# First two token units in sequence, with the first six weight tiles of block 0 multiplied at half width

### Which function is being tuned?

```python
for t in range(S):      # q, k, v, alpha: (4, 8, 768, 48)
    state = alpha[:, :, t, :, None] * state + einsum('bhd,bhe->bhde', k[:, :, t], v[:, :, t])
    y[:, :, t] = einsum('bhd,bhde->bhe', q[:, :, t], state)
x = y.transpose(0, 2, 1, 3).reshape(3072, 384)
p = domain_probs / (domain_probs.sum(-1, keepdims=True) + 1e-09)
for e in range(4):      # w1 (4, 384, 1024), w2 (4, 1024, 384)
    out += p[:, e:e + 1] * (maximum(x @ w1[e], 0.0) @ w2[e])
h = out @ w_in          # (384, 2048)
y = (h - tanh(h)) @ w_out
```

### Which lines change?

Unit 0 runs its levels and its tail ahead of unit 1's; unit 1's levels go between the steps of unit 0. As soon as unit 0's 256 tokens are in place, the first six weight tiles are multiplied for them alone (`first_half`, `second_half`, jobs 0 to 5), with the rest of unit 1 between the products; then the same six tiles are multiplied for unit 1's tokens (jobs 6 to 11), and tile 6 goes on at full width. The results of the half-width jobs lie in quarter slots of HH, HL and GG. Each unit has its own moves. The low parts of weight tiles 2 and 3 go from VectorE to GpSimd, and the weight tiles are loaded at other places of the order. Two banks more are lent for unit 1's turn and tail. The counts that the engines wait for are shifted to match. Of the diff, the shifted waits and the orders that only follow from them are left out.

```diff
 STEPS = MOVE + 1
+HALF = 6
...
+LATE = (6, 7, 5, 6, 7, 5)
...
         def fill_bank(u, k):
+            if u == 1 and k >= 14:
+                return bank[LATE[k - 14]]
...
+        def half_slot(j):
+            return slice(2 * TB + j % 4 * UT, 2 * TB + j % 4 * UT + UT)
+        def half_tokens(j):
+            return slice(j // HALF * UT, j // HALF * UT + UT)
+        def half_bank(j):
+            return h_bank[j % 2][:, 0:UT]
         def h_slot(g):
...
             sp.dma_start(probs_d, PT[0:E * NTB * TT, :]).then_inc(prob_saved, 16)
+            scored_level(0, 0)
+            load_values(0)
+            scored_level(0, 2)
+            stage(0)
+            scored_level(0, 4)
+            stage(1)
             scored_level(1, 0)
-            load_values(0)
-            scored_level(0, 1)
             load_values(1)
             scored_level(1, 1)
-            stage(0)
-            scored_level(0, 2)
-            stage(1)
-            scored_level(1, 2)
             stage(2)
-            scored_level(0, 3)
-            stage(3)
+            sp.wait_ge(filled[0], filled_at(0, 17))
             sp.wait_ge(prob_saved, 16)
             probs(0)
+            scored_level(1, 2)
+            stage(3)
+            scored_level(1, 3)
+            stage(4)
+            move_first(0)
+            stage(5)
             attention(0, SCORES[1])
             attention(0, SCORES[1] + 1)
             attention(0, TURN + 1)
-            stage(4)
-            stage(5)
-            move_first()
+            sp.wait_ge(filled[1], filled_at(1, 17))
             stage(6)
             stage(7)
             attention(0, ATTEND + 1)
+            for g in range(2):
+                stage(g + RING)
+                save(g)
+            move_first(1)
             for m in range(NTB):
                 for s in range(SLOTS):
                     g = m * SLOTS + s
...
                 last.then_inc(hid, 1)
+            def first_half(j):
+                g = j % HALF
+                weights_in(0, g)
+                if g == 0:
+                    pe.wait_ge(x_low[j // HALF], 3)
+                if j == 0:
+                    pe.wait_ge(stated[0], stated_at(0, states_in(0)))
+                if j >= 2:
+                    pe.wait_ge(scaled, j - 1)
+                order, t = (2, 0, 1), half_tokens(j)
+                for kt in order:
+                    if g == 0:
+                        pe.wait_ge(moved[kt], moved_at(j // HALF))
+                    nc.tensor.matmul(half_bank(j), w1(g, 0, kt), x_part(0, 0, kt)[:, t], start=(kt == order[0]), stop=False)
+                    nc.tensor.matmul(half_bank(j), w1(g, 0, kt), x_part(0, 1, kt)[:, t], start=False, stop=False)
+                    last = nc.tensor.matmul(half_bank(j), w1(g, 1, kt), x_part(0, 0, kt)[:, t], start=False, stop=(kt == order[-1]))
+                last.then_inc(hid, 1)
+            def second_half(j):
+                g, t = j % HALF, half_tokens(j)
+                pe.wait_ge(low, j + 1)
+                for kt in range(KT):
+                    if j == 0 and kt == 2:
+                        emptied(1, 12)
+                    out, c = o_bank[kt][:, t], slice(kt * P, kt * P + P)
+                    nc.tensor.matmul(out, w2(g, 0)[:, c], HH[:, half_slot(j)], start=(j == 0), stop=False)
+                    nc.tensor.matmul(out, w2(g, 1)[:, c], HH[:, half_slot(j)], start=False, stop=False)
+                    last = nc.tensor.matmul(out, w2(g, 0)[:, c], HL[:, half_slot(j)], start=False, stop=False)
+                last.then_inc(used, 1)
             def first(m, s):
                 g = m * SLOTS + s
...
             diagonal(0)
-            paired_scores(0, 0)
+            for level in range(3):
+                paired_scores(0, level)
             diagonal(1)
+            paired_scores(0, 3)
+            paired_scores(0, 4)
             pe.wait_ge(prob_laid, 1)
             paired_scores(1, 0)
-            paired_scores(0, 1)
+            paired_scores(0, 5)
             paired_scores(1, 1)
-            for level in range(2, NL):
-                for u in range(AHEAD):
-                    paired_scores(u, level)
             turn(0, 0)
             turn(0, 1)
+            paired_scores(1, 2)
+            deltas(0)
+            paired_scores(1, 3)
+            attend(0, 0)
+            attend(0, 1)
+            paired_scores(1, 4)
+            paired_scores(1, 5)
+            keep_clock(h_bank[0], 6)
+            first_half(0)
             turn(1, 0)
             turn(1, 1)
-            deltas(0)
+            first_half(1)
+            first_half(2)
             deltas(1)
-            keep_clock(bank[7], 8)
-            attend(0, 0)
-            attend(0, 1)
+            second_half(0)
+            first_half(3)
+            second_half(1)
+            first_half(4)
+            second_half(2)
+            first_half(5)
             attend(1, 0)
             attend(1, 1)
+            second_half(3)
+            second_half(4)
+            second_half(5)
             diagonal(AHEAD)
-            keep_clock(bank[1], 6)
+            for j in range(HALF, 2 * HALF):
+                first_half(j)
+                if j >= HALF + 3:
+                    second_half(j - 3)
             for m in range(NTB):
-                for s in range(SLOTS1):
+                for s in range(HALF if m == 0 else 0, SLOTS1):
+                    if m == 0 and s < HALF + 3:
+                        second_half(HALF + s - 3)
                     first(m, s)
-                    if s >= LEAD:
+                    if s >= (HALF + LEAD if m == 0 else LEAD):
                         for kt in range(KT):
                             last = second(m, s - LEAD, kt)
...
+            def high_half(j):
+                act.wait_ge(scaled, j + 1)
+                if j >= 4:
+                    act.wait_ge(used, j - 3)
+                nc.scalar.activation(HH[:, half_slot(j)], GG[:, half_slot(j)], ACT.Copy).then_inc(high, 1)
...
             act.wait_ge(zeroed, AHEAD)
             swap_totals(0)
-            swap_totals(1)
             carry_last(0)
-            for g in range(LEAD - 1):
-                split_high(g)
+            split_high(0)
             lay(0, 0)
             lay(0, 1)
-            split_high(LEAD - 1)
+            split_high(1)
             join(0)
+            swap_totals(1)
             carry_own(0)
             carry_last(1)
+            split_high(2)
+            high_x(0)
+            move_first(0)
+            split_high(3)
+            high_half(0)
+            split_high(4)
+            high_half(1)
+            split_high(5)
+            high_half(2)
+            high_half(3)
             carry_own(1)
-            high_x(0)
+            high_half(4)
+            high_half(5)
             high_x(1)
-            move_first()
-            split_high(LEAD)
-            split_high(LEAD + 1)
+            move_first(1)
+            for j in range(HALF, 2 * HALF):
+                high_half(j)
+                if j < RING:
+                    split_high(j)
             for m in range(NTB):
-                for s in range(SLOTS1):
+                for s in range(HALF if m == 0 else 0, SLOTS1):
...
+            def scale_half(j):
+                if j == 0:
+                    dve.wait_ge(probs_in, 16)
+                dve.wait_ge(hid, j + 1)
+                if j >= 4:
+                    dve.wait_ge(high, j - 3)
+                at = j % HALF // FPE * TB + j // HALF * UT
+                nc.vector.scalar_tensor_tensor(GG[:, half_slot(j)], half_bank(j), 0.0, PB[:, at:at + UT],
+                                               op0=ALU.max, op1=ALU.mult).then_inc(scaled, 1)
+            def low_half(j):
+                dve.wait_ge(high, j + 1)
+                nc.vector.tensor_tensor(HL[:, half_slot(j)], GG[:, half_slot(j)], HH[:, half_slot(j)].bitcast(fp32),
+                                        ALU.subtract).then_inc(low, 1)
...
             paired_rotate(0, 0)
+            paired_pick(0, 0)
+            paired_rotate(0, 1)
+            paired_pick(0, 1)
+            paired_rotate(0, 2)
+            paired_pick(0, 2)
             dve.wait_ge(a_in[1], 16)
             spread_queries(1)
+            paired_rotate(0, 3)
+            paired_pick(0, 3)
+            paired_rotate(0, 4)
+            paired_pick(0, 4)
             pick_diagonal(1, 0)
             pick_diagonal(1, 1)
             paired_rotate(1, 0)
-            paired_pick(0, 0)
-            for level in range(1, NL):
-                paired_rotate(0, level)
-                paired_pick(1, level - 1)
-                paired_rotate(1, level)
-                if level % 2:
-                    paired_raise(1, level)
-                paired_pick(0, level)
-            paired_pick(1, NL - 1)
+            paired_rotate(0, 5)
+            paired_pick(0, 5)
+            paired_pick(1, 0)
+            paired_rotate(1, 1)
+            paired_pick(1, 1)
+            states(0)
+            paired_rotate(1, 2)
```

(132 more changed lines are left out.)

44 lines of the change are left out of this document (19 added, 25 removed).

### Where does the old version spend its time?

One profiled execution on the slowest core, in us unless ns is written; L12 is line 12 of the kernel. 1 busy time (PEld: TensorE's weight loads), 2 busy tenths in 40 slices (PEclk: granted clock), 3 DMA queues, 4 the chain that ended last, 5 costly groups with the idle time before them and its releaser, 6 DMA issues.

```text
span 1358.1 us, 26620 instructions
## 1 busy us (share of the span) xinstructions
PE 1332.7 (98%) x10589; PEld 1130.3 (83%) x10589; DVE 860.6 (63%) x1698; ACT 568.9 (42%) x1063; POOL 280.2 (21%) x270
## 2 busy tenths in 40 slices
PE   5899999999999999999999999999999999999999
PEld 5778788988888998888898888898888889888888
DVE  6885857966654956565785565585656477333395
ACT  1525257832334741414761323574131476111185
POOL 4766762003240001313000314000132000000000
PEclk8899999999999999999999999999999999999999
DMA  6597789976566556565656656755655465655552
GB/s 191 163 311 240 273 285 306 358 253 206 193 220 233 198 186 218 190 214 199 226 190 204 210 193 210 246 186 186 218 201 170 165 221 188 214 201 187 193 187 86
DMA packets 104683, 289.23 MB, mean 213 GB/s; under 512 B 9936, under 2 KB 64304, under 8 KB 104560
## 3 DMA queue, kind: packets, MB, share of 16 engines
q1 hardware_dynamic: 104128, 287.22, 62.5%
q10 hardware_dynamic: 432, 0.31, 0.1%
HBM read 242.61 MB, written 42.52 MB: 210 GB/s over the span
## 4 chain that ended last, share of the span: by engine, by line
PE 95%; DVE 1%; issue 1%; POOL 1%; DMA 1%; ACT 1%; SPq 0%; ACTq 0%; DVEq 0%; POOLq 0%
PE bank L836 15%; PE bank L837 14%; PE bank L838 14%; PE bank L869 10%; PE bank L871 10%; PE bank L870 10%; PE bank L894 5%; PE bank L896 5%; PE bank L895 5%; PE bank L730 3%; PE bank L788 1%; PE bank L708 1%; PE bank L750 1%; PE bank L760 1%; PE bank L774 1%
## 5 line engine op out<-in xcount | busy, mean ns | idle before, releaser
L1071 ACT ACTIVATE HH<-GG 128x512 fp32r<-128x512 f32 x192 | 121.2, 631 | 615.2 <-PE bank L871 469.1
L836 PE MATMUL bank<-XB,RG 128*128 128x512 f32 x864 | 344.4, 399 | 2.7 <-DMA XB<-XS 1.7
L837 PE MATMUL bank<-XB,RG 128*128 128x512 f32 x864 | 338.8, 392 | 0.0
L838 PE MATMUL bank<-XB,RG 128*128 128x512 f32 x864 | 338.5, 392 | 0.0
L1320 DVE SCALAR_TENSOR_TENSOR GG<-bank,PB 128x512 f32<-128x512 f32 x192 | 134.6, 701 | 315.7 <-PE bank L838 315.7
L869 PE MATMUL bank<-HH,RG 128*128 128x512 f32 x576 | 224.3, 389 | 0.2 <-DVE HL L1326 0.2
L870 PE MATMUL bank<-HH,RG 128*128 128x512 f32 x576 | 224.2, 389 | 0.0
L871 PE MATMUL bank<-HL,RG 128*128 128x512 f32 x576 | 224.1, 389 | 0.0
L1529 POOL TENSOR_TENSOR KU<-KU,TOT 128x256 f32<-128x256 f32 x80 | 61.6, 798 | 677.8 <-PE bank L730 677.8
L836 PEld LDWEIGHTS bank<-XB,RG 128*128 128x128 f32 x864 | 162.2, 188 | 40.8 <-issue 2.9
L838 PEld LDWEIGHTS bank<-XB,RG 128*128 128x128 f32 x864 | 162.1, 188 | 34.8
(11 more groups left out here) (123 smaller groups left out, 1683.6 us busy)
## 6 DMA issues: line engine op xcount, KB each, us to landing
RG<-scratch SPq DMA_DIRECT2D x240, 768.0 KB, 4.3
scratch<-RG SPq DMA_DIRECT2D x48, 768.0 KB, 5.3
VS<-vp SPq DMA_DIRECT2D x11, 768.0 KB, 5.8
PB<-probs SPq DMA_DIRECT2D x6, 1024.0 KB, 8.8
AU<-qka SPq DMA_DIRECT2D x11, 512.0 KB, 5.3
R<-qka SPq DMA_DIRECT2D x11, 512.0 KB, 6.0
KU<-qka SPq DMA_DIRECT2D x11, 512.0 KB, 5.3
WS<-w SPq DMA_DIRECT2D x28, 192.0 KB, 3.5
```

Of the source, the lines that this page charges most:

```text
L836: nc.tensor.matmul(out, w1(g, 0, kt), x_part(m, 0, kt), start=(kt == order[0]), stop=False)
L837: nc.tensor.matmul(out, w1(g, 0, kt), x_part(m, 1, kt), start=False, stop=False)
L838: last = nc.tensor.matmul(out, w1(g, 1, kt), x_part(m, 0, kt), start=False, stop=(kt == order[-1]))
L1071: nc.scalar.activation(HH[:, h_slot(g)], GG[:, h_slot(g)], ACT.Copy).then_inc(high, 1)
```

### How long did it take before?

| | before |
|---|---|
| median of 3 runs | 1359.35 us (1357.65 to 1362.71) |
| the profiled execution, time and span | 1360.02 us, 1358.1 us |
| PE busy | 1332.7 us, 98% of the span |
| DVE, ACT, POOL busy | 860.6, 568.9, 280.2 us |
| chain that ended last | PE 95%, DVE 1%, issue 1%, POOL 1%, DMA 1%, ACT 1% |
| PE in 40 equal slices | 5899999999... (9 from the third slice on) |

### What happened to the run time?

Slower: a run takes 1.2% more time than it did.

| | before | after |
|---|---|---|
| median of 4 runs | 1358.94 us (1357.65 to 1362.71) | 1376.46 us (1375.94 to 1377.37) |
| ratio | 1 | 1.0125, interval 1.0104 to 1.0146 |
| profiled execution: time, span | 1360.02, 1358.1 us | 1376.34, 1374.5 us |
| PE busy, share of the span | 1332.7 us, 98% | 1336.7 us, 97% |

The change costs 17.5 us; 1360 us, in a range from 1351 to 1368 us, was forecast. The spans differ by 16.4 us. PE's busy time grew by 4.0 us, so some 12 us are idle time of TensorE.

The account below looks back on a forecast made before the run. A chain of small steps, not TensorE, was taken to bound the opening. A start 1.5 us later plus 1 us of half-width issue, less about 2 us of overlap, made 1359.4 + 0.5, about 1360 us, range 1351 to 1368 us.

Parts of the forecast that it names:

- a chain and not TensorE bounds the opening: From score levels to the copies completing x, small steps bound the kernel; wide products start at about 61.1 us.
- only an earlier effective start wins: After the opening TensorE is nearly always busy, a matmul every 0.23 us, so only an earlier effective start can win.
- unit 0's levels end near 34 us: Unit 0's six levels, started near 10 us and delayed some 3 us by unit 1's tables, end near 34 us.
- one unit's tail (from the turn to the copies) takes 18 to 19 us: Lay, states, carry, attend, split and copy for one unit take 18 to 19 us, against 20.7 us for two.
- the first half-width product starts near 53 us: Unit 0's first product, behind its levels and tail, starts near 53 us, 8 us sooner than before.
- unit 1's tokens land near 75 us: Unit 1's turn comes behind unit 0's first product; its tail, stretched by half-width work, ends near 75 us.
- 62.6 against 61.1 us: Effective start: 75 us less 12.4 us of useful work for unit 0 is 62.6 us, 1.5 us later than before.
- half width costs 2 us by its step: 256 columns step at about 0.125 us, not 0.115: 216 matmuls add about 2 us, half behind the 75 us.
- The 2 us taken off the sum for overlap that might be undercounted: About 2 us subtracted from 1.5 + 1 us for overlap in the opening that the estimate may undercount.
- The strongest way to the other side (1351 us): Unit 1's chain hides under unit 0's products, tokens near 66 us, about 1351 us; chance of over 0.5% faster: 0.18.

### Why was the prediction wrong?

**What happened.** The main cause of the 17.5 us is that the levels of units 0 and 1 no longer run in turns. A level is a loop of scores on TensorE, keys on GpSimd and rotation on VectorE, in which each engine waits for the others; two units in turns fill each other's waits. In turns the units' last scores ended at 38.2 and 40.4 us. In sequence unit 0's end at 32.9 us, 5.3 us sooner, and unit 1's at 54.1 us, 13.7 us later. With the new order alone and no half-width product the kernel took 1371.3 us, and its first product got going at 73.4 us instead of 61.2 us: 12.2 us of start, 12.2 us of time. Together with the half-width products the effective start (the first product for unit 1, less the work already done for unit 0) is 8.1 us late. With both splits and copies mended, putting the levels back in turns took another 7.7 us off (1370.3 to 1362.6 us). Behind the start, 2.0 us are lost in unit 1's half-width products and 6.3 us in a stall of TensorE at weight tiles 7 to 9: 16.4 us in all, which is what lies between the two profiled executions.

**That a chain and not TensorE bounds the opening, and that only an earlier effective start wins: right for the opening.** Of the lag of 16.4 us half is there at the start. But the forecast took the stretch behind the start as safe, and the other half was lost there.

**That unit 0's levels end near 34 us: right** (32.9 us, turn at 35.1 us).

**That one unit's tail (from the turn to the copies) takes 18 to 19 us where two took 20.7 us, so that the first half-width product starts near 53 us: wrong in this kernel.** The last copy landed 20.8 us behind the turn, at 55.8 us, and the product started at 56.4 us. One unit's tail is shorter than two: in the kernels with levels in turns and unit 0's tail first it took 16.8 and 17.2 us. What the estimate left out is unit 1's levels between the steps. The attend step took 3.4 us with the granted clock at 0.50 where it took 1.9 us at full clock (in a kernel with the levels in turns); what that costs the kernel was not tested. And the first product stood in TensorE's queue behind unit 1's last scores, which waited until 53.0 us for GpSimd, and behind filler matmuls, although the copies for its first matmuls had landed at 51.7 us. With unit 1's levels moved ahead, the first matmuls ran at 53.5 us.

**That unit 1's tokens land near 75 us: wrong, and the largest error.** Its first product started at 81.0 us. I hung unit 1's tail on unit 0's first product, and took the levels of unit 1 to be out of the way. 3.4 us of the error are unit 0's own late start. Unit 1's levels stood in the queues behind unit 0's tail: with both the splits of two weight tiles and unit 1's copies taken earlier, its first product started at 78.8 us and the kernel took 1370.3 us; with unit 1's levels moved ahead as well, 75.3 us and 1367.3 us. In its tail two more things came in. VectorE's low parts took up to 2.29 us each instead of 0.41 us beside GpSimd, and the copies shared the DMA engines and the SyncE queue with loads and saves of weight tiles. With GpSimd's tables held back, the low parts were short and the tokens ready at 73.6 us, but SyncE issued the copies only at 77.6 us and the kernel took 1379.0 us; with the copies put first as well it took 1373.4 us. The effective start was thus 68.6 us against 60.5 us before, 8.1 us later, where I had 62.6 against 61.1 us, 1.5 us later.

**That half width costs 2 us by its step, half of it behind unit 1's landing: small, as forecast, but the step is not the cost of half width.** The step is 0.12 us, a pair of jobs takes 2.16 us, against 2.07 us for the same work at full width: 12 x 0.09 = 1.1 us in all. The stretch of unit 1's jobs lost 2.0 us, of which 1.1 us are twelve matmuls at the 1.2 GHz level (0.21 us each) behind the wait.

**The term that was missing: the stall at tiles 7 to 9, 6.3 us.** The sum had nothing for it. With half-width tiles TensorE has four products' worth between two steps of unit 2's attention where it had six, 9.9 instead of 13.95 us with the scores, while VectorE's work for the step stays. ScalarE also took the high parts of tiles 8, 9 and 10 in one bunch, so GpSimd's low parts fell together with VectorE's rotation for unit 2, which took 7.84 instead of 4.71 us; TensorE ran dry, and the granted clock fell to half. With the twelve half-width jobs and the old order of the levels the kernel took 1369.4 us, and with the two splits taken earlier 1365.3 us. With the splits taken earlier a stall of 2.6 us stays; the stretch is then 12.5 us long in each of five kernels, with VectorE busy for 4.9 of 5 us or more. With only two tiles at half width TensorE has its six products' worth back, and the stretch is 13.94 us long, without a stall. So that this stall comes from the thinner work fits all numbers, but no run changed it alone.

**The 2 us taken off the sum for overlap that might be undercounted: wrong.** No run shows such a gain, and all that was not counted went the other way.

**The clock was a follower.** It fell behind waits of TensorE, and the matmuls behind the wait for unit 1 lost 1.1 us by it, those behind the stall at most 0.7 us. With filler products in the wait for unit 1 the clock stayed at full level, and the kernel took 1378.6 us, 2 us more than with the change as it is; there the filler itself held unit 1's first product for 0.8 us.

**The strongest way to the other side (1351 us), with unit 1's chain hidden under unit 0's products, did not come either.** The chain was hidden in one kernel with six tiles, the one with the levels in turns, the tails staggered and the splits taken earlier: no wait for unit 1 and 1.4 us ahead of before at tile 6. But its first product started at 56.6 us, not near 53 us, and the stall of 2.6 us at tiles 7 to 9 remained, so its trace is 1.3 us behind at the end of the expert layer. It took 1362.6 us, 4.4 us more than before; where the other 3 us are is not shown. With two tiles at half width the kernel took 1359.8 us against 1357.9 us.

### What carries over to other kernels?

Two independent chains of short steps, each bound by latency between engines, should run in turns, if both are needed: here finishing one first made it earlier by much less (5.3 us) than it made the other later (13.7 us). Before work is moved into a wait, ask what else stands in the same in-order queues, the DMA issues of SyncE among them (the first product stood ready here behind another unit's scores), and whether the narrower pieces still cover the steps of other work that are timed by them. Limits hide each other: earlier splits alone gave 1 us and together with earlier copies 6 us (the copies alone were not tried), and tables held back alone lost 2.6 us and together with earlier copies gave 3 us.

### What did the runs show of the hardware?

- VectorE's subtraction of two SBUF tiles (128x256) took 0.41 us alone and up to 2.29 us beside GpSimd; the multiply out of PSUM with one SBUF tile stayed at 0.41 us. In the kernel after the slow one ran from 67.36 to 69.65 us, beside a multiply of GpSimd from 66.99 to 69.37 us:

```profile
66.99 2.38 POOL L1624 TENSOR_TENSOR R<-R,AU 128x1024 f32<-128x1024 f32 x1
```

  It ended 0.28 us after GpSimd's, as if it had waited for that one's end. The Trainium skill, in SBUF — State Buffer, section SBUF: two separate sides, says that VectorE and GpSimd take a shared pair of ports as an exclusive lock for a whole instruction, the one that starts first ahead of the other, and that a VectorE instruction with two SBUF inputs takes part in this when the one of GpSimd reads SBUF. The trace agrees: GpSimd's had started 0.37 us before, and VectorE's took 2.29 us against 0.41 us.
- Halving the columns halves the step at full clock almost exactly: 0.23 us for 512 columns and 0.12 us for 256, each with its own load of weights.
- A DMA issue of the SyncE queue took 0.42 to 0.48 us, mostly (up to 1.87 us), so 20 of them are, by estimate from these rows, a delay of 9 us for whatever stands behind.
- The granted clock fell to 0.50 at 81.7 us, 0.7 us after TensorE had taken up work again behind 2.1 us of waiting, and stood there until 85.1 us; so the matmuls that paid for it were those behind the wait.
- The profile of one execution and the medians can differ by more than a small effect: with two tiles at half width the marks are 0.55 us ahead of before, and the median is 1.9 us behind.
